# Slot products moved into the experts' first tile, 512-column fillers around the table's products

## What was changed

The 20 matmuls of the slot probabilities leave the routing's TensorE program and run behind tile 0's transposes in the experts; the two VectorE instructions that read them run after tile 0's splits. Tile 0's second product waits for `prob_slot`, since its output uses the same PSUM bank. Ahead of the table's products (those of `tok_in`), 20 fillers of 128 float32 columns become 20 of 512 float32r columns, and 18 of the same kind are new behind them.

```diff
@@ routing, vector @@
-        dve.wait_ge(p_step, PROB_PS)
-        step(nc.vector.tensor_copy(prob_lo[:, :], ps_prob[:, TW:TW + MAX_TILES]))
-        nc.vector.tensor_tensor(prob_slot[:, :], ps_prob[:, 0:MAX_TILES], prob_lo[:, :], ALU.add).then_inc(routed["prob"], 1)
@@ routing, tensor @@
+        def keep_busy(n):
+            for j in range(n):
+                a = 4 * WC
+                nc.tensor.matmul(ps_prob[:, :], weights[:, a:a + P], weights[:, a + BANK:a + 2 * BANK], start=True, stop=True)
...
-        keep_running(20)
+        keep_busy(20)
         for c in range(BT):
             if c % GC == 0:
                 pe.wait_ge(tok_ready, c // GC + 1)
             ins = nc.tensor.matmul(ps_tok[:, 0:TW], in_row[:, c, :], tok_in[:, c, :], start=(c == 0), stop=(c == BT - 1))
         ins.then_inc(p_step, 1)
+        keep_busy(18)
+
+    def slot_probabilities(pe):
         pe.wait_ge(prob_in_ready, 2)
         for c in range(BT):
             ins = nc.tensor.matmul(ps_prob[:, 0:2 * TW], in_row[:, c, :], prob_in[:, c, :, :], start=(c == 0), stop=(c == BT - 1))
         ins.then_inc(p_step, 1)
+
+    def take_probabilities(dve):
+        dve.wait_ge(p_step, PROB_PS)
+        nc.vector.tensor_copy(prob_lo[:, :], ps_prob[:, TW:TW + MAX_TILES]).then_inc(lo_taken, 1)
+        dve.wait_ge(lo_taken, 1)
+        nc.vector.tensor_tensor(prob_slot[:, :], ps_prob[:, 0:MAX_TILES], prob_lo[:, :], ALU.add).then_inc(routed["prob"], 1)
@@ experts, vector, end of a tile's splits @@
+            if i == 0:
+                take_probabilities(dve)
@@ experts, tensor, second_product @@
             if i:
                 pe.wait_ge(y_done, i)
+            else:
+                pe.wait_ge(routed["prob"], 1)
@@ experts, tensor, end of tile @@
+            if i == 0:
+                slot_probabilities(pe)
```

More of the change, by code:

```diff
@@ L516, in _, with routing @@
             keep_running(8)
-def routing(nc, block, ctx, own, logits, one, idx, prob_slot, slot_flat, tile_rank1, rank_tiles, routed):
+def routing(nc, block, ctx, own, weights, logits, one, idx, prob_slot, slot_flat, tile_rank1, rank_tiles, routed):
     def sb(name, shape, dt=FP):
@@ L567, in routing @@
     count_ready, tok_ready, prob_in_ready = sem("count_ready"), sem("tok_ready"), sem("prob_in_ready")
-    p_step = sem("p_step")
+    p_step, lo_taken = sem("p_step"), sem("lo_taken")
     KEEP_PS, FRESH_PS, E_PS, SUMS_PS, TOK_PS, PROB_PS = range(1, 7)
@@ L708, in _ @@
         ins.then_inc(p_step, 1)
+    def take_probabilities(dve):
[3 more added lines that the diff above has]
+        nc.vector.tensor_tensor(prob_slot[:, :], ps_prob[:, 0:MAX_TILES], prob_lo[:, :], ALU.add).then_inc(routed["prob"], 1)
+    return slot_probabilities, take_probabilities
 class Handover:
@@ L739, in __init__, with experts @@
         self.ys_stores = [len(range(n, MAX_TILES, 2)) for n in range(2)]
-def experts(nc, block, ctx, own, hand, weights, idx, prob_slot, tile_rank1, rank_tiles, routed, x_out, u_in, w1, w2, x_dram, ys_dram,
+def experts(nc, block, ctx, own, hand, weights, probabilities, idx, prob_slot, tile_rank1, rank_tiles, routed, x_out, u_in, w1, w2, x_dram, ys_dram,
             V, w_ch1, w_ch2, ident):
@@ L778, in experts @@
     raw_used, y_ps, z_done, ys_out = hand.raw_used, hand.y_ps, hand.z_done, hand.ys_out
+    slot_probabilities, take_probabilities = probabilities
     LAST_TILE = MAX_TILES - 1
@@ L1395, in build @@
                 with ExitStack() as own:
-                    routing(nc, block, ctx, own, logits, consts, idx, prob_slot, slot_flat, tile_rank1, rank_tiles, routed)
+                    probabilities = routing(nc, block, ctx, own, weights, logits, consts, idx, prob_slot, slot_flat, tile_rank1, rank_tiles, routed)
                 early.close()
@@ L1400, in build @@
                     late.enter_context(nc.sbuf_tensor("both_halves", [P, 2 * 4 * WC], FR, side="right"))
-                    experts(nc, block, ctx, late, hand, weights, idx, prob_slot, tile_rank1, rank_tiles, routed, x_out, u_in, w1, w2, x_dram, ys_dram,
+                    experts(nc, block, ctx, late, hand, weights, probabilities, idx, prob_slot, tile_rank1, rank_tiles, routed, x_out, u_in, w1, w2, x_dram, ys_dram,
                             V, w_ch1, w_ch2, ident[:, :])
```

## The computation

```python
attn_out = _attn_ref(**attn_kwargs)                  # 4 x 8 heads, 576 tokens, causal with a decay
x = attn_out.transpose(0, 2, 1, 3).reshape(B, S, H * D)
# middle layer, for every token:
    fresh_e = int(np.argmax(logits[b, s]))
    e = fresh_e if s == 0 or local_gate[b, s] < 0.5 else prev_e
    p = softmax(logits[b, s])
    h = np.maximum(x[b, s] @ w1[e], 0.0)
    out[b, s] = p[e] * (h @ w2[e])
# last layer:
u = x + (x^T U V)^T
return u + np.maximum(u @ w_ch1, 0.0) @ w_ch2
```

## The kernel as it stood

| | before |
|---|---|
| time, median of 3 (lowest to highest) | 1036.83 us (1034.37 to 1037.87) |
| profiled execution: its own time, its span | 1037.7 us, 1035.9 us |
| TensorE busy, share of the span | 1004.9 us, 97% |
| VectorE, ScalarE, GpSimd busy | 42%, 30%, 35% |
| first indirect gathers, issue to landing (median) | 4.0 us |
| routing, from its first VectorE instruction to the first gather's issue | 244.93 to 261.21 us |
| experts' first matmul of a product | 269.19 us |

### Profiler output for the unedited kernel

How to read it: one execution, slowest core, us unless ns; L and a number is a source line. 1 busy time by engine, 2 the same in 40 slices (tenths; PEclk the granted TensorE clock), 3 DMA queues, 4 the chain that set the end, 5 groups by cost and what they waited for, 6 DMA issues and landing times.

```text
span 1035.9 us, 16505 instructions
## 1 busy us (share of the span) xinstructions
PE 1004.9 (97%) x5721; PEld 793.0 (77%) x5721; DVE 435.2 (42%) x1076; ACT 315.5 (30%) x798; POOL 364.7 (35%) x514
## 2 busy tenths in 40 slices
PE   6999999998799999999999979999999999999998
PEld 4666666667687777777777768988888888888887
DVE  5667777776444444444444435422121212212111
ACT  4777777772213322213200016411111111111110
POOL 5877766650777755546500014310010001000000
PEclk9999999999699999999999999999999999999999
DMA  6776556522576545445400534020020002001001
GB/s 172 181 188 155 144 143 148 147 52 54 150 237 202 177 145 140 141 132 155 122 22 26 176 100 155 2 61 1 0 65 18 1 1 82 1 1 41 1 1 40
DMA packets 119395, 97.86 MB, mean 94 GB/s; under 512 B 83762, under 2 KB 86195, under 8 KB 119316
## 3 DMA queue, kind: packets, MB, share of 16 engines
q1 hardware_dynamic: 99604, 54.45, 18.9%
q10 hardware_dynamic: 16272, 29.43, 9.9%
q0 software_dynamic: 3440, 12.91, 4.1%
HBM read 79.52 MB, written 17.54 MB: 94 GB/s over the span
## 4 chain that ended last, share of the span: by engine, by line
PE 73%; DVE 2%; DMA 1%; issue 0%; POOL 0%; ACT 0%; DVEq 0%; POOLq 0%
PE ps_hm L1290 19%; PE ps_ym L1306 15%; PE ps_h L979 14%; PE ps_y L994 14%; PE ps_z L1306 4%; PE ps_t L1015 2%; PE ps_z L1000 2%; PE ps_x L955 1%; PE ps_ut L1276 1%; PE ps_prob L707 0%; PE ps_u L1267 0%; DMA x<-ys_dram,slot_flat 0%; DVE in_row L634 0%; DVE x L1172 0%; PE ps_ym L1316 0%
## 5 line engine op out<-in xcount | busy, mean ns | idle before, releaser
L802 POOL TENSOR_TENSOR weights<-xw_raw,weights 128x512 fp32r<-128x512 f32 x112 | 143.5, 1290 | 72.3 <-ACT weights L863 71.2
L1190 DVE SCALAR_TENSOR_TENSOR hT_lo<-ps_hm,hT_hi 128x512 fp32r<-128x512 f32 (+1 forms) x80 | 51.0, 638 | 250.8 <-ACT hT_hi L1245 250.7
L979 PE MATMUL ps_h<-weights,xT_hi 128*128 (+1 forms) x400 | 140.9, 434 | 3.4 <-issue 1.8
L1245 ACT ACTIVATE hT_hi<-ps_hm 128x512 fp32r<-128x512 f32 (+1 forms) x80 | 44.4, 555 | 296.1 <-PE ps_hm L1290 295.9
L994 PE MATMUL ps_y<-weights,hidT_hi 128*128 (+1 forms) x400 | 128.1, 401 | 2.0 <-DVE hidT_lo L938 2.0
L863 ACT CAST weights<-xw_raw 128x512 fp32r<-128x512 f32 x112 | 68.8, 620 | 193.2 <-DMA xw_raw<-in_w 104.8
L1111 POOL DMA_INDIRECT x<-ys_dram,slot_flat x18 | 17.1, 947 | 292.3 <-DMA out_y<-x 182.7
L1290 PE MATMUL ps_hm<-uT_hi,wa_hi 128*128 128x512 f32 (+1 forms) x320 | 119.6, 374 | 0.4 <-DVE wa_lo L1147 0.4
L1290 PE MATMUL ps_hm<-uT_hi,wa_lo 128*128 128x512 f32 (+1 forms) x320 | 117.9, 368 | 0.0
L1290 PE MATMUL ps_hm<-uT_lo,wa_hi 128*128 128x512 f32 (+1 forms) x320 | 117.8, 368 | 0.0
L979 PEld LDWEIGHTS ps_h<-weights,xT_hi 128*128 128x128 f32 x400 | 75.5, 194 | 29.8 <-issue 15.0
(11 more groups left out here) (191 smaller groups left out, 1698.8 us busy)
## 6 DMA issues: line engine op xcount, KB each, us to landing
xw_raw<-in_w ACTq DMA_DIRECT2D x112, 256.0 KB, 2.9
cum_bc<-cum_dram SPq DMA_DIRECT2D x32, 288.0 KB, 3.8
ys_dram<-ys SPq DMA_DIRECT2D x25, 256.0 KB, 2.8
out_y<-x SPq DMA_DIRECT2D x18, 256.0 KB, 2.1
q_raw<-in_q SPq DMA_DIRECT2D x32, 128.0 KB, 2.5
k_raw<-in_k SPq DMA_DIRECT2D x32, 128.0 KB, 2.5
v_raw<-in_v SPq DMA_DIRECT2D x32, 128.0 KB, 2.5
pre_raw<-in_w SPq DMA_DIRECT2D x16, 256.0 KB, 3.2
```

The lines of the kernel that those rows point to most:

```text
L802: nc.gpsimd.tensor_tensor(piece(rank, p, 1), w_raw[(k - 1) % RAW], piece(rank, p, 0), ALU.subtract).then_inc(raw_used, 1)
L979: ins = nc.tensor.matmul(ps_h[half][:, :], x[:, xc], weights[:, w], start=(c == 0 and j == 0), stop=(c == DC - 1 and j == 2))
L1190: nc.vector.scalar_tensor_tensor(hT_lo[g % RING][:, 0:w], ps_h[g % 2][:, 0:w], 0.0, hT_hi[g % RING][:, 0:w], ALU.max, ALU.subtract).then_i ...
L1245: nc.scalar.activation(hT_hi[g % RING][:, 0:w], ps_h[g % 2][:, 0:w], ACT.Relu).then_inc(h_hi_done, 1)
```

## Timing with the edit

About level: a run takes 0.32% less time than it did.

| | before | after |
|---|---|---|
| time, median of 14 (lowest to highest) | 1036.87 us (1034.37 to 1039.02) | 1033.47 us (1031.67 to 1036.87) |
| ratio to before, 95% interval | | 0.9968 (0.9958 to 0.9978) |
| profiled execution: time, span | 1037.7 us, 1035.9 us | 1034.39 us, 1032.6 us |
| mean granted clock of the profiled execution | 0.99 | 0.995 |
| mean granted clock, median of the timed runs | 0.990 (25 runs, beside the first four experiments) | 0.997 (14 runs) |

The kernel became faster by 3.4 us. The clock row points to how. A mean of 0.990 over 1036 us means 2 x 0.010 x 1036 = 20.7 us at half clock; 0.997 means 6.2 us. The runs of after roughly order themselves by it too: the two fastest (1031.67 and 1031.92 us) had a clock of 0.998, the slowest (1036.87 us) 0.993.

A forecast was written before the change was run, and what follows sets the result against it. TensorE was taken to bound the kernel, never stopping from tile 1 on, except in the change's own stretch. Terms -3.7 + 1.7 + 0.8 = -1.2 us gave 1035.6 us, 8 times in 10 between 1032.6 and 1038.0.

The forecast's parts named there:

- Start and clock of the first product: Tile 0's first product on TensorE: starts 1.1 us earlier, and full clock gives 2.6 us more, 3.7 us gained.
- The slot products reappear behind tile 0's transposes: On TensorE there they cost 2.9 to 4.5 us, covering 1.8 us idle; net loss 1.1 to 2.7, say 1.7.
- Tile 1's product longer at half clock: Tile 1's first product: slot products are light work behind an idle stretch, so half clock lasts longer, 0.8 us lost.
- ScalarE's ninth cast later by 2 us: In ScalarE's queue the cast waits for the probabilities some 2 us longer; the weights' lead absorbs it.
- The way to slower: Fillers at half clock (7.7 us) delay transposes past 267.8, both products slow, slot products on top: about 1039.5 us; slower 0.10.

The follow-up runs named there:

- the first four experiments: Move without new fillers, 0.9989; before plus 9 fillers and wide ones ahead, 0.9999; whole change with old fillers ahead, 0.9975; with slot products behind tile 1's first product, 1.0083.

## Afterwards

### Why the prediction was right on the direction and too small in size

The forecast was a gain of 1.2 us, and the range 1032.6 to 1038.0 us holds the measured 1033.47; its width came from the spread of the runs, and its point, 1035.6, was 2.1 us too high: the hit owes as much to the width as to the reasoning. "Faster by over 0.3%", which it became by the ratio (0.32%, interval 0.22 to 0.42%), had been given 0.22.

Three names first: the table's products are the 20 small matmuls that give `idx`, the slot products the 20 that give the probabilities, the first product of a tile its first 24 dense matmuls.

The main cause of the measured 3.4 us is TensorE's granted clock around the first tiles of the experts. Before, it was at its lower level (1.2 GHz of 2.4) from 260.7 to 274.4 us and again from 281.2 to 284.6 us, and the two first products took 8.23 and 7.42 us. After, it was there only from 261.3 to 264.7 us, under fillers (matmuls that nobody reads), and they took 5.84 and 5.69 us. With the 18 fillers left out alone the first product took 8.24 us again and the kernel 1035.34 us (0.9977 of before; the change 0.9968); with the slot products put behind tile 1's first product instead of ahead of it (and tile 3's gather issued earlier, so that it doesn't interfere) tile 1's took 7.40 us and the kernel 1038.44 us, as much as before (ratio 1.0005). Over all eight traces tile 1's first product took 5.68 or 5.69 us in the four kernels with the slot products ahead of it, and 7.40 to 7.42 us in the other four. Tile 0's took 7.64 to 8.61 us in the four without the 18 fillers, and 5.84 to 5.86 us in three of the four with them; in the fourth it took 7.4 us, because the clock stayed up under the fillers and fell inside the product. So the fillers make a full clock there likely, not certain.

The Trainium skill, on its page "TensorE: Matmul & The Clock Gate", in the section "HAM oscillation — how this bites in real kernels" (HAM is its name for what sets the clock), says that a matmul kernel which idles between bursts pays the return of the clock again each time. This case's traces agree for tile 1: behind 1.82 us without work the clock fell and the product took 7.42 us, and with the slot products in that gap 5.69. For tile 0 an idle stretch is not the whole of it: after the change no gap followed the table's products, and the clock still fell behind them, at 261.3 us.

Point by point:

- **Start and clock of the first product, -3.7 us forecast.** Right: -1.01 for the start and -2.39 for its length, -3.40 together. That the clock would fall despite the fillers and return while they run was forecast for 260.7 us and some 3.5 us into the fillers; it fell at 261.3 and returned at 264.7, which is 4.6 us into them, and the fillers ended at 266.1 (forecast 265.9). No row gave the 3.5 us.
- **The slot products reappear behind tile 0's transposes, a net loss of 1.7 us forecast.** Mis-sized: 0.34 us. They took 2.15 us, less than the table products' 2.93 that I had measured them by, because those were paced by VectorE's one-hot matrices as they came (2.94 us for the four of them); and they filled the whole gap of 1.8 us, the register load's 1.2 us included, since TensorE worked them off while its sequencer went ahead (the register operations for the next matmuls start at 277.1 us, the slot products end at 277.6).
- **Tile 1's product longer at half clock, +0.8 us forecast.** This is the step that failed. I took the slot products for light work that adds to an idle stretch. They replaced it, and the clock stayed at 1.00: -1.73 us instead of +0.8. With the move alone, all new fillers left out, that product took 5.68 us, so it is the slot products that do it. Of the 3.6 us between the forecast sum and the traces' this step is 2.5.
- **ScalarE's ninth cast later by 2 us, absorbed by the weights' lead.** It did come 2 us later (279.06 instead of 277.01) and the weights were in time, but I looked at the wrong reader. GpSimd's gather of tile 3 stands behind the splits of those weights. It was issued at 292.89 instead of 291.14 us and TensorE wanted it at 296.74 instead of 301.53, so with some 3.9 us to landing its lead went from 6.5 us to nothing. It coincides with the 0.27 us of "issue" and 0.26 more in the product behind it, 0.52 us given back; that this small loss is the gather is argued from those times, not shown by a run of its own. With the slot products behind tile 1's first product the same queue cost 7.5 us (1045.93 against 1038.44 us with five gathers ahead of the splits), and the trace with the five gathers ahead has no gap at this place.
- **The way to slower**, fillers at half clock throughout and both products slow, was not seen as a whole. Two parts of it were: with the old fillers ahead, the 18 ran mostly at half clock, took 6.37 us and delayed the transposes to 267.8 us; with the slot products behind tile 1's first product, both products were slow in one trace (7.4 and 7.41 us), behind fillers at full clock.

The sum by the traces: -3.40 + 0.34 - 1.73 = -4.79 us at the end of tile 0's second product (measured -4.78), 0.52 given back at tile 1, 1.55 in the last tile of that one execution, and 0.56 gained ahead of the mixer, which makes -3.3 us.

What stays open: how the 3.4 us divide. By ratios the move alone gave 0.11% (0 to 0.23%), the move with the wide fillers ahead 0.23%, with the 18 behind instead 0.25%, all of it 0.32%, each known to 0.1%. Whether the wide fillers ahead of the table's products matter. Whether enough fillers would do without the move. And why the medians differ by 3.4 us only, where the pair of traces would differ by 4.9 without the fall in the last tile.

### What to carry to other kernels

Look for small matmuls and short waits just ahead of a long dense stretch: here their price was less their own time, 4.47 us mostly hidden behind the gather, than the clock that the dense stretch started with. Move the small ones into an idle gap elsewhere, and fill the wait up to the data's landing with dense matmuls that end about when it lands; in one trace they ended 1.7 us after it and the product started that much later. When something becomes available later, follow the whole queue of the engine that waits for it: here the reader that mattered was not the next tile's weights but a gather that stood behind their splits.

### What the runs showed of the hardware

- The same code does not always meet the clock's fall at the same place. The two kernels with the slot products behind tile 1's first product have the same TensorE instructions up to there. In one trace the clock fell at 260.9 us, under the fillers, and the first product took 5.86 us; in the other it was 1.00 through all 18 fillers and fell at 268.5 us, inside the product, which took 7.4 us:

```profile
263.00:264.00 1.00, 1.00 (x6) 0.84 (x5) 0.92 (x7) 0.00 (x0) 0.95 (x1) 1.00 0.59 97
...
269.00:270.00 1.00, 1.00 (x4) 0.81 (x3) 0.00 (x0) 0.15 (x1) 0.00 (x0) 0.50 0.71 217
```

- So part of the spread of a kernel's times goes with the clock: in the 10 runs of the kernel with 9 fillers and no move, 0.988 went with 1039.96 us and 0.997 with 1032.68 us.
- The register load that opens tile 1 (`value_load`) costs 1.2 to 1.3 us of "issue" when TensorE is empty, and nothing when 20 small matmuls are queued ahead of it. That this "issue" is the load is read from the code: tile 0's first product has no such load and shows 0.14 us.
